# Attention sums with their 1e-9 stored beside them, and an aligned head of TensorE's loop

## The edit

The four sums of a batch used to be added to a tile `eps` that holds four times 1e-9. Now each sum lies beside a 1e-9 in a tile of pairs, and one reduce over the pairs takes the place of the addition of two tiles. The calls of `s_low` in VectorE's loop are written at another place: `s_low(n - 2)` at the start of pass n, rather than `s_low(n - 1)` at the end of pass n, except in the last passes. TensorE's loop is made with its first instruction on the first slot of an instruction fetch block.

```diff
-        s_min, s_sum, s_inv = (short_mem.place("s_" + n, [P, BUFS, 4], F32) for n in ["min", "sum", "inv"])
-        eps = short_mem.place("eps", [P, 4], F32)
+        s_min, s_inv = (short_mem.place("s_" + n, [P, BUFS, 4], F32) for n in ["min", "inv"])
+
+        s_sum = short_mem.place("s_sum", [P, BUFS, 4, 2], F32)
...
                     act.activation(a, a, ACT.Exp, bias=s_min[:, buf, u:u + 1], scale=-1.0,
-                                   accum_out=s_sum[:, buf, u:u + 1]).then_inc(s_exp, 1)
+                                   accum_out=s_sum[:, buf, u, 0:1]).then_inc(s_exp, 1)
...
-            then(dve.memset(eps[:, :], 1e-9))
+            then(dve.memset(s_sum[:, :, :, 1:2], 1e-9))
...
-                dve.tensor_tensor(s_inv[:, buf, :], s_sum[:, buf, :], eps[:, :], ALU.add).then_inc(s_added, 1)
+                dve.tensor_reduce(s_inv[:, buf, :], s_sum[:, buf, :, :], AX.X, ALU.add).then_inc(s_added, 1)
...
                 for n in range(BATCHES):
+                    if 2 <= n < BATCHES - 1:
+                        s_low(n - 2)
                     if n + 2 < BATCHES:
                         s_mask(n + 2)
...
                     s_norm(n)
                     if n == BATCHES - 1:
                         mlp_square(0, 0, True)
-                    if n >= 1:
+                    if n >= BATCHES - 2:
                         s_low(n - 1)
...
-                with pe.Fori(0, 3) as lap:
+                with nc.Fori(0, 3, engines=(pe.engine,), head_slot={pe.engine: 0}) as lap:
                     for n in range(2, 2 + LAP):
                         step(n, lap)
```

## The computation

```
scores = scale * np.matmul(q, k.transpose(0, 1, 3, 2))      # 2 batches, 8 heads, 768 positions, 64 wide
scores = np.where(is_sink | in_window, scores, -1000000000.0)
scores = scores - np.max(scores, axis=-1, keepdims=True)
a = np.exp(scores)
a = a / (np.sum(a, axis=-1, keepdims=True) + 1e-09)
x = np.matmul(a, v)                                         # then 1536 rows of 512
x = np.square(np.maximum(x @ w_in, 0)) @ w_out              # 512 -> 2048 -> 512
# then a router picks 2 of 8 experts for each row (512 -> 1024 -> 512)
```

## Baseline

| quantity | value |
|---|---|
| time, median of 3 runs | 709.91 us (709.6 to 711.34) |
| profiled execution: time, span | 711.62 us, 709.8 us |
| busy: PE, DVE, ACT, POOL | 696.9, 318.8, 280.0, 119.5 us |
| chain that ended last: PE, ACT, DVE | 85%, 7%, 5% of the span |
| chain: ACT exponentials L687, DVE masks L983, DVE L1016 | 4%, 2%, 1% of the span |

### Profiler output for the unedited kernel

The page is one execution under the profiler, slowest core; times in us unless marked ns, Lnnn a source line. Parts: engine busy times, 40 slices in busy tenths (PEclk is TensorE's granted clock), DMA queues, the critical chain, the costliest instruction groups (busy, mean ns, idle before and its releaser), DMA issues.

```text
span 709.8 us, 12450 instructions
## 1 busy us (share of the span) xinstructions
PE 696.9 (98%) x4976; PEld 623.0 (88%) x4976; DVE 318.8 (45%) x790; ACT 280.0 (39%) x563; POOL 119.5 (17%) x137
## 2 busy tenths in 40 slices
PE   8999999999999999999999999999999999999995
PEld 7888878888788887888889889999999999999984
DVE  6899845422313423124656164625344352625310
ACT  4777734322222223122632162535344444535310
POOL 4178000000000040000604211011110203021122
PEclk9999999999999999999999999999999999999999
DMA  8899309930000030004515809091735638181133
GB/s 252 255 326 294 116 8 367 388 110 1 0 1 1 0 122 1 0 1 150 194 46 217 245 9 316 5 306 24 270 66 191 145 93 232 47 286 25 24 40 47
DMA packets 40099, 92.63 MB, mean 130 GB/s; under 512 B 6762, under 2 KB 7018, under 8 KB 40042
## 3 DMA queue, kind: packets, MB, share of 16 engines
q1 hardware_dynamic: 33368, 78.21, 32.3%
q0 software_dynamic: 6528, 13.66, 9.5%
q10 hardware_dynamic: 146, 0.00, 0.0%
HBM read 67.03 MB, written 24.82 MB: 129 GB/s over the span
## 4 chain that ended last, share of the span: by engine, by line
PE 85%; ACT 7%; DVE 5%; issue 1%; POOL 1%; POOLq 0%; DVEq 0%
PE ps L1673 21%; PE ps L1480 18%; PE ps L1567 17%; PE ps L1706 15%; PE ps L1689 6%; ACT s_probs L687 4%; DVE s_probs L983 2%; PE ps L1659 2%; PE ps L1718 1%; ACT s_probsT L693 1%; PE ps L1575 1%; PE ps L1594 1%; PE ps L1588 1%; DVE s_inv L1016 1%; PE ps L1450 1%
## 5 line engine op out<-in xcount | busy, mean ns | idle before, releaser
L619 POOL DMA_INDIRECT out<-y_sb,meta_tok x32 | 52.2, 1631 | 262.7 <-ACT y_sb L856 143.0
L1208 DVE TENSOR_TENSOR w_lo<-w_raw,w_hi 128x2048 fp32r<-128x2048 f32 x36 | 82.5, 2291 | 27.1 <-ACT w_hi L794 27.0
L1269 DVE SCALAR_TENSOR_TENSOR hT_lo<-ps,hT_hi 128x416 fp32r<-128x416 f32 (+2 forms) x64 | 37.8, 592 | 118.2 <-ACT hT_hi L830 118.2
L993 DVE SCALAR_TENSOR_TENSOR g_sb<-ps,g_sb 128x512 f32<-128x512 f32 x48 | 33.2, 692 | 119.5 <-ACT g_sb L707 119.2
L707 ACT ACTIVATE g_sb<-ps 128x512 f32<-128x512 f32 x48 | 28.7, 597 | 142.1 <-PE ps L1480 140.7
L1567 PE MATMUL ps<-w_hi,gT_hi 128*128 128x512 f32 x184 | 72.5, 394 | 0.5 <-DVE gT_lo L1005 0.3
L1567 PE MATMUL ps<-w_lo,gT_hi 128*128 128x512 f32 x184 | 72.5, 394 | 0.0
L1567 PE MATMUL ps<-w_hi,gT_lo 128*128 128x512 f32 x184 | 71.5, 389 | 0.0
L1706 PE MATMUL ps<-hT_hi,w_hi 128*128 128x416 f32 x192 | 69.5, 362 | 0.0
L830 ACT ACTIVATE hT_hi<-ps 128x416 fp32r<-128x416 f32 (+2 forms) x64 | 33.1, 517 | 92.0 <-PE ps L1673 91.9
L794 ACT ACTIVATE w_hi<-w_raw 128x2048 fp32r<-128x2048 f32 x36 | 68.9, 1915 | 0.0
(11 more groups left out here) (188 smaller groups left out, 1223.7 us busy)
## 6 DMA issues: line engine op xcount, KB each, us to landing
w_raw<-w SPq DMA_DIRECT2D x32, 1024.0 KB, 9.3
v_sb<-v SPq DMA_DIRECT2D x8, 832.0 KB, 5.1
expert_rows<-pad_rows SPq DMA_DIRECT2D x24, 262.0 KB, 8.5
xg<-expert_rows SPq DMA_DIRECT2D x24, 212.9 KB
w_raw<-w_in SPq DMA_DIRECT2D x4, 1024.0 KB, 8.9
w_raw<-w_out SPq DMA_DIRECT2D x4, 1024.0 KB, 9.4
out<-pad_rows SPq DMA_DIRECT2D x16, 256.0 KB, 9.2
vt_sb<-v_tail SPq DMA_DIRECT2D x8, 480.0 KB, 7.0
```

What stands on the lines that cost most here:

```text
L619: pool.indirect_dma_start(out=out, out_offset=bass.IndirectOffsetOnAxis(ap=meta_tok[0:rows, s, t:t + 1], axis=0), in_=y_sb[0:rows, n % 2, ...
L993: dve.scalar_tensor_tensor(g_sb[:, b, :], ps[:, l1_bank(f, first), :], 0.0, g_sb[:, b, :], ALU.max, ALU.mult)\
L1208: dve.tensor_tensor(piece(w_lo, s, i), piece(w_raw, s, i), piece(w_hi, s, i).bitcast(F32), ALU.subtract).then_inc(ready, 1)
L1269: dve.scalar_tensor_tensor(hT_lo[:, fs[0]:fs[-1] + 1, cols], ps[:, H_BANKS[i % 3], 0:len(fs) * n].rearrange("p (f s) -> p f s", s=n), 0.0, ...
```

## On the chip

Slower: a run takes 0.56% more time than it did.

The changed kernel takes 714.52 us (median of 8 runs, 712.59 to 718.69); the kernel before takes 710.62 us (8 runs, 709.6 to 712.2). The ratio is 1.0056, 95% interval 1.0037 to 1.0076: the change makes the kernel 3.9 us slower. The profiled execution took 712.59 us, the shortest of the eight, with a span of 710.8 us against 709.8 before; so the two traces differ by 1.0 us only, the smaller part of the loss.

The account below looks back on a forecast made before the run. Attention was taken as bound by a loop through ScalarE and VectorE, with TensorE setting the end in the dense stages. 709.9 less 0.7 for the addition and 0.1 for the aligned head gave 709.1 us, range 707.6 to 710.5.

Parts of the forecast that it names:

- the price of the aligned head: TensorE's loop: the aligned head changes only instruction fetch and was counted as 0.1 us won.
- one hole of 0.63 us: TensorE in attention, before: the one hole that looks like fetch, off the path since the next repeats nearly keep their period.
- VectorE's wait: Addition in attention: 0.15 us alone, 0.81 us beside GpSimd's two-input w_lo, for which it seems to wait; the reduce probably does not.
- at most 0.85, some 0.7 likely: Attention's loop: the gain in us from the faster addition, limited to what the loop lost over 17 repeats.
- the low half does not move: VectorE's loop: low(n-2) stays between norm(n-1) and mask(n+2) for every batch, and the 3.445 us period stays.
- The way to slower that was named: Padding shifts later TensorE code, putting fetch holes into the dense stages; five would give 712.3 us; chance of slower 0.08.
- ScalarE and VectorE set the pace: Attention: a loop through both engines, from mask to next mask, bounds it and repeats every 3.445 us.

Follow-up runs that it names:

- the sums alone: The changed kernel with TensorE's loop made as before, its head where it falls, reduce over pairs and low-half place kept: 710.43 us, ratio 0.9995.

## Afterwards

### Why the prediction was wrong

**The main cause.** Aligning the head of TensorE's loop made the kernel slower, alone and by the whole amount: with the head alone aligned the kernel takes 714.33 us against 710.87, a ratio of 1.0065 (1.0042 to 1.0089); with all of the change but the aligned head it takes 710.43, 0.9995 (0.9981 to 1.0008). TensorE reaches blocks of its own instructions before they can be run: at each hole of these kernels it goes on 1.2 to 1.7 us after the end of an instruction packet. In this part of attention the next mask waits for its products.

**The step that failed** is the price of the aligned head, put at 0.1 us in favour. The prediction saw one hole of 0.63 us in the trace before, took it to be instruction fetch, found it off the path, and did not ask how many blocks of the loop come just in time. In place of the 0.1 us won, the head alone lost 3.5 us. (The base moved as well: the 709.91 us of three runs, from which the forecast was added up, became 710.6 and 710.9 with 8 and 22 runs, so 0.7 to 1.0 us of the miss is not the change's.) Two things went missing. First, the padding is skipped, not run: TensorE comes to the next block sooner, with no instructions in between to run while it loads. The branch over the padding took 1576 ns, against 76 to 240 ns for the branches of the laps before, and TensorE stood for 1.23 us. The packet that ended before TensorE went on had started at 17.9 us, 1.0 us before the branch, and in the kernel before one starts at 17.8: the block came no later, it was wanted sooner. The Trainium skill says of this in its page "Runtime: NRT & Kernel Launch", section "Instruction fetch mechanics", that a taken branch to a page that is not loaded makes a fetch of that page necessary before execution goes on. This trace agrees in the wait, but here the fetch was already under way when the branch began; the price comes from the trace. Second, a later block of the first lap arrives late because its packet stands among data loads: the second hole was 1.06 us in the changed kernel's trace and 2.06 with the head alone, and when those loads were cut short the packet came at 27.35 us instead of 29.65 and the hole vanished (one execution). The same section of the Trainium skill calls the cost of crossing into the next block mostly hidden; here it was not, with the DMA queues 96% busy.

**A branch by itself was not the cost.** With the head on the 129th slot the branch into the loop took at most 235 ns and no hole stood at the entry, yet holes of 1.18 and 0.90 us came inside the first lap and the kernel took 1.0053 times the time before (1.0032 to 1.0074). So the branch is not what counts; that it is where the borders of the blocks fall against the work fits these runs, but no run moved the borders alone.

**The clock is a further part, by estimate.** The two holes took 2.06 us from the path of the profiled execution, and the sums gave 0.84 of it back; the medians differ by 3.9 us. In the eight runs of the changed kernel the mean granted clock was 0.990 to 0.997, on average 0.9934; in eight runs of the kernel before, beside another experiment, it was 0.995 to 0.998, on average 0.9965. Lost clock is then 4.7 us of a mean span of 713.2 and 2.5 us of 709.2, an estimate of 2.2 us for the difference. Runs at the same mean clock fit this: at 0.995 the changed kernel takes 713.08 us (3 runs) against 711.47 (9 runs), 1.6 us more. With the head alone the clock makes less: by the same working it is 0.8 us of the 3.5 us, and at 0.997 to 0.998 that kernel takes 713.22 us (3 runs) against 709.94 (12 runs), 3.3 us more, which is what its holes of 1.21 and 2.06 us add up to.

The trace with the head alone shows a fall in attention: after the 2.06 us hole the granted clock is 0.50 from 34 to 36 us, and one batch takes 4.43 us instead of 3.32. Its mean over the span is 0.995 all the same, like that of the trace before, which falls at 372 to 376 us (0.59) where this one stays at 1.00. With the first weight loads issued some 10 us later the clock fell in both places, and the mean was 0.992; in attention that was after a hole of 1.92 us. After holes of 1.75 us and less it did not fall in attention. The length alone does not decide: in the profiled execution with the sums alone TensorE stood 2.80 us for data at 57.9 us, 10 us behind a hole of 0.55, and the granted clock stayed at 1.00. No run took the fall away while keeping the holes, so how much of the 3.9 us the clock makes is estimated, not measured, and what lets it fall stays open. A rival for the rest is not excluded: that the second hole, 1.06 to 2.06 us in the four traces of kernels with the aligned head and full data loads, was longer in other executions than in the profiled one.

**What held.** VectorE's wait was read rightly: an addition of two tiles, four elements to a partition, 0.15 us alone, lasted up to 1.2 us while GpSimd ran a two-input operation and ended with it, and the reduce of one tile never took over 0.149 us. "SBUF — State Buffer" of the Trainium skill, section "SBUF: two separate sides", gives the rule: a VectorE operation with two inputs in SBUF and a GpSimd operation that reads SBUF hold their shared ports in turn, each for its whole length. The traces agree: the 1.2 us addition ended 0.03 us behind GpSimd's operation. The size held too: 0.84 us over 15 batches where "at most 0.85, some 0.7 likely" was forecast; by time alone, 0.44 us between the medians, it cannot be told from nothing. And the low half does not move: with its calls put back the kernel takes 713.97 us, 1.0043 times the time before (1.0022 to 1.0063), like the change.

**The way to slower that was named**, padding that shifts later code into holes, was right in kind: it put 712.3 us on it, at a chance of 0.08. It looked for the holes in the dense stages. There were none: the delay is 1.15 us where the dense stage begins and 1.0 at the end. They fell into attention, where the prediction had ScalarE and VectorE set the pace. TensorE's slack there is 0.12 us in a batch (3.32 of 3.445), so of holes of 1.23 and 1.06 us 2.06 went to the path. The 0.63 us hole before was read rightly for where it stood: TensorE had run ahead by then (from 16.20 to 26.18 us three batches of its scores took 0.35 us less than three periods), and the two batches across the hole took at most 0.15 us more than two periods.

### What to carry to other kernels

Before moving a loop's head, find the holes that TensorE waits out for "issue" and the packets of its instruction queue: what matters is whether each block of the first pass can be run when it is reached, which here was 1.2 to 1.7 us after its packet's end. Slots that are jumped over give no time for the next block, and here a block came late where the DMA queues were full of data. Read a change that has three parts by each part, in the order in which the engines run, before adding up: here one part did nothing, one won under a microsecond, one lost three and a half.

### What the runs showed of the hardware

A packet of TensorE's instructions, 16 KB (0.62 MB in 38 packets), took 1.08 to 2.01 us in the changed kernel's first 45 us, and TensorE went on 1.2 to 1.7 us after the packet's end at each hole, so its landing alone is not the moment it can be run. The loop's instructions are loaded once: in the changed kernel the queue that brings TensorE's instructions brought no packet between 43.4 and 86.2 us, while two more laps of the same blocks ran. Two holes of 1.92 and 2.06 us, some 11 us behind others of 1.27 and 1.21 us, were each followed by a granted clock of 0.50, 1.2 GHz; one of 1.75 us behind another of 1.25 was not, nor one of 2.80 us, 10 us behind one of 0.55.
